# Most weight entries kept in the scratch as fp32 sums and split into hi and lo on the way into the ring

## The chip, the cores and the metric

The kernel runs on 1 core of a Trainium2 chip. The metric is the device time of one execution in microseconds (us). The time before is the median of 3 runs.

## The reference

The input is a linear attention over 8 batches of 576 tokens with 8 heads of 64, then a token-and-channel mixer and a second channel mixer with a normalization.

```python
q_s = softmax(q over d);  k_s = softmax(k over tokens)
x  = q_s @ (k_s^T v)                    # per head; x is [8, 576, 512]
u  = x + (relu(x^T @ w_tok1) @ w_tok2)^T
y  = u + relu(u @ w_ch1) @ w_ch2        # stage B: 512 -> 1536 -> 512
xn = (y - mean) / sqrt(var + 1e-6) * g_ln
out = y + relu(xn @ w_ch1c) @ w_ch2c    # stage C: 512 -> 2048 -> 512
```

All is float32. The kernel gets this accuracy from TensorE's f32r type with three products per pair: hi*hi, hi*lo and lo*hi, where hi is the rounded value and lo the rest.

## The kernel before

First comes an attention stage (A) of one step per batch, which leaves u in DRAM. Stages B and C then go over the 4,608 tokens in five supergroups each (10 positions); a position has 3 or 4 calls that mix in (7 entries each) and one that mixes out (21 or 28 entries). The 7 products of a call are those of a 2x2 block scheme with 7 in place of 8 products, so its weights are sums of blocks. An entry is one 128 x (2 x 2 x 256) piece of weights, hi and lo, of 512 KB, read from a DRAM scratch into a ring of 4, and TensorE does 12 matmuls with it. The scratch is filled by "units": POOL loads the raw weights, makes 4 sums, ACT rounds them to hi, POOL (in A) or VectorE (in B) makes lo, and POOL stores both. There are 12 units for stage B and 16 for C; eight are made during A and the others at entries listed in HI_AT, while stage B runs. The order of work on each engine is fixed by the program, and semaphores tie the engines.

Of the kernel before, what the change touches and what calls it, by code (L numbers as in the profile page):

```python
# [8 lines left out]
def mixer_kernel(nc, q, k, kT, v, w_tok1, w_tok2, w1b, w2b, g_ln, w1c, w2c, out):  # L9
    fp32, f32r = mybir.dt.float32, mybir.dt.float32r  # L10
    ALU, ACT, AX = mybir.AluOpType, mybir.ActivationFunctionType, mybir.AxisListType
    P = 128
# [35 lines left out]
    RW, RO = 4, 3  # L48
    NX = 2 * NSG

    CALLS = []
# [17 lines left out]
    HI_AT = {e: u for e, u in HI_AT.items() if u < U0["C"] + UNITS["C"]}  # L69

# [30 lines left out]
    ws_dram = {s: nc.dram_tensor(f"w_scratch_{s}", [ENTRIES[s], P, 2, 4 * P], fp32).ap() for s in "BC"}  # L101
# [10 lines left out]
    with ctx:  # L112
# [16 lines left out]
        w_ring = sb("w_ring", [P, RW, 2, 2, 2 * P], f32r)  # L129
        xn = sb("xn", [P, NC * 2 * NMAX], fp32)  # L130
        last_pair = sb("last_pair", [P, 4 * 2 * NMAX], fp32)
        with ExitStack() as u:
            w_op = sb("w_op", [P, 2, 8, 2 * P], fp32, u)
            w_out0 = sb("w_out0", [P, 7, 2, 2 * P], f32r, u)
# [40 lines left out]
        w_out = (w_out0, last_pair[:, 0:14 * 2 * P].bitcast(f32r).rearrange("p (q s f) -> p q s f", q=7, s=2))  # L175
# [40 lines left out]
        wp_stored = [sem(f"wp_stored{i}") for i in range(2)]  # L216
        w_in = [sem(f"w_in{i}") for i in range(RW)]
        x_in, x_sum, x_hi_made, x_lo_made = sem("x_in"), sem("x_sum"), sem("x_hi_made"), sem("x_lo_made")
# [35 lines left out]
        def units_stored(eng, n):  # L254

            eng.wait_ge(wp_stored[0], 16 * ((n + 1) // 2))
            eng.wait_ge(wp_stored[1], 16 * (n // 2))
# [17 lines left out]
        def _(sp):  # L275
# [54 lines left out]

            load_q(0, ST, first=True)
# [10 lines left out]
            for i in range(NB - 1):  # L342
                if i == NB // 2:
                    sp.wait_ge(u_stored, 16 * NC * 2)
                    for c in range(NC):
                        load_x(0, c)
                step(i, 2 if i < NB - 2 else 1)

            def load_entry(n):

                c = [c for c in CALLS if c.e0 <= n][-1]
                local = n - [x for x in CALLS if x.pos == c.pos][0].e0
                if c.sg == 0:
                    e = (n - c.e0) % c.epp
                    units = 2 * c.j + 2 if c.j >= 0 else HC[c.stage] + 2 * e + 2
                    units_stored(sp, U0[c.stage] + units)
# [22 lines left out]
            for n in range(RW):  # L379
                load_entry(n)  # L380
            step(NB - 1, 0)
            phase_a_over(sp)
            for c in CALLS:
                for n in range(7 * c.epp):
                    p, e = n // c.epp, n % c.epp
                    if c.e0 + n + RW < ALL_ENTRIES:
                        load_entry(c.e0 + n + RW)
# [17 lines left out]
        def _(pool):  # L405
            def load_unit(n):

                stage = "B" if n < U0["C"] else "C"
                m = n - U0[stage]
                if m < HC[stage]:  # L410
                    src, c, f = w1_v[stage], m % 2, m // 2 * 2 * P
                else:
                    src, c, f = w2_v[stage], m - HC[stage], 0
                wait(pool, wp_lo, 2 * (n - 1))
                dst = w_op[:, n % 2, :, :]
                pool.dma_start(dst[:, 0:8:7, :], src[:, 0, c, :, f:f + 2 * P]).then_inc(wp_in[n % 2], 16)
                pool.dma_start(dst[:, 5:7, :], src[:, 1, c, :, f:f + 2 * P]).then_inc(wp_in[n % 2], 16)

# [11 lines left out]
            def lo_unit(n):  # L430
                pool.wait_ge(wp_hi, n + 1)
                for lo, hi in ((0, 4), (4, 7)):
                    x = w_out[n % 2]
                    nc.gpsimd.tensor_tensor(x[:, lo:hi, 1, :], w_op[:, n % 2, lo:hi, :], x[:, lo:hi, 0, :],  # L434
                                            ALU.subtract).then_inc(wp_lo, 1)

            def store_unit(n):

                stage = "B" if n < U0["C"] else "C"
                m = n - U0[stage]  # L440
                if m < HC[stage]:
                    dst = ws_dram[stage][m // 2 * 7:m // 2 * 7 + 7, :, m % 2, :]
                else:
                    second = ws_dram[stage][7 * G1S[stage]:, :, :, :].rearrange("(q e) p k f -> q e p k f", q=7)
                    dst = second[:, (m - HC[stage]) // 2, :, m % 2, :]
                pool.wait_ge(wp_lo, 2 * (n + 1))
                pool.dma_start(dst.rearrange("q p f -> p q f"),
                               w_out[n % 2].rearrange("p q s f -> p q (s f)").bitcast(fp32)).then_inc(wp_stored[n % 2], 16)
# [39 lines left out]
            def step(i, later):  # L488
# [6 lines left out]
                if first:  # L495
                    sub_q(1, ST)
                    lo_q(1)
                    load_unit(0)
                    return
                load_unit(i)  # L500
                if later:
                    sub_q(i + 1, ST)
                sum_unit(i - 1)
                if later:
                    lo_q(i + 1)
                lo_unit(i - 1)
                store_unit(i - 1)

            batches(step)
            load_unit(NB)  # L510
            sum_unit(NB - 1)
            lo_unit(NB - 1)
            store_unit(NB - 1)
# [8 lines left out]
        def _(act):  # L522
# [24 lines left out]
            def hi_unit(n):  # L547
                act.wait_ge(wp_sum, 4 * (n + 1))
                wait(act, wp_stored[n % 2], 16 * (n // 2))
                nc.scalar.copy(w_out[n % 2][:, :, 0, :], w_op[:, n % 2, 0:7, :]).then_inc(wp_hi, 1)  # L550
# [21 lines left out]
            def step(i, later):  # L572
# [34 lines left out]
                if later == 0:  # L607
                    hi_unit(i - 1)
                    hi_x(0, 1)
                if later:  # L610
                    exp_q(i + 1, ST[0:2])
                for c in range(NC):
# [15 lines left out]
                    if later == 0 and c == 0:  # L628
                        hi_x(0, 2)
                    if later == 0 and c == 1:  # L630
                        hi_x(0, 3)
                if later:
                    hi_q(i + 1, ST[3:])
                if later and not first:
# [63 lines left out]
            hi_unit(NB - 1)  # L698
            for c in CALLS:
                if c.j >= 0:  # L700
                    last = c.j == G1S[c.stage] - 1
                    for p in range(7):
# [8 lines left out]
                        if c.e0 + p in HI_AT:  # L711
# [11 lines left out]
                else:  # L723
                    for n in range(7 * c.epp):
                        if n >= c.epp - 1:
                            hi_o(c, n // c.epp, n % c.epp)
                        if c.e0 + n in HI_AT:
# [9 lines left out]
        def _(dve):  # L737
# [101 lines left out]
            def lo_unit(n, part):  # L839
                lo, hi = ((0, 4), (4, 7))[part]  # L840
                dve.wait_ge(wp_hi, n + 1)
                x = w_out[n % 2]
                nc.vector.tensor_tensor(x[:, lo:hi, 1, :], w_op[:, n % 2, lo:hi, :], x[:, lo:hi, 0, :],
                                        ALU.subtract).then_inc(wp_lo, 1)

            def step(i, later):
# [36 lines left out]
                if later == 0:  # L883
                    inputs_over(dve)
                    lo_x(0, 0)
                    lo_x(0, 1)
                    sum_x(0, 1)
# [5 lines left out]
                for c in range(NC):  # L893
# [20 lines left out]
                    if later == 0 and c == 0:  # L914
                        lo_x(0, 2)
                        sum_x(0, 2)
                    if later == 0 and c == 1:
                        lo_x(0, 3)
                        lo_x(0, 4)
                    if later == 0 and c == 3:  # L920
                        lo_x(0, 5)
                        sum_x(0, 3)
                        lo_x(0, 6)
# [144 lines left out]
            for c in CALLS:  # L1068
                after = CALLS[c.index + 1] if c.index + 1 < len(CALLS) else None
                split = c.pos + 1 < NX and c.pos != NSG - 1  # L1070
                if c.j >= 0:
                    last = c.j == G1S[c.stage] - 1
                    for p in range(7):
# [4 lines left out]
                        for part in range(2):  # L1078
                            if c.e0 + p - 1 - part in HI_AT:
                                lo_unit(HI_AT[c.e0 + p - 1 - part], part)  # L1080
# [18 lines left out]
                else:  # L1099
                    for n in range(7 * c.epp):  # L1100
# [9 lines left out]
                        for part in range(2):  # L1110
                            if c.e0 + n - 1 - part in HI_AT:
                                lo_unit(HI_AT[c.e0 + n - 1 - part], part)
# [17 lines left out]
        def _(pe):  # L1130
# [162 lines left out]
            def product(c, p):  # L1293
# [70 lines left out]
```

## Time and profile before

| | before |
|---|---|
| time, median of 3 | 1565.81 us (1565.07 to 1571.12) |
| profiled execution | 1569.97 us, span 1568.2 us |
| PE busy | 1478.0 us (94%) |
| DVE busy | 1070.6 us (68%) |
| ACT busy | 698.6 us (45%) |
| POOL busy | 313.6 us (20%) |
| HBM read / written | 348.26 / 79.69 MB |
| ring loads, B / C | 210 / 280 of 512 KB |

PE is TensorE, DVE VectorE, ACT ScalarE, POOL GpSimd. A busy share is an average over stages with different limits. The chain that ended last is PE for 73% of the span, DMA for 10%, DVE for 8% and POOL for 4%.

### The profile page before, as it was taken

To read this page: it belongs to the slowest core of one execution; us is meant where nothing else is said; L and a number is where in the kernel's file an instruction comes from. 1 tells how busy PE (TensorE), PEld (TensorE's weight loads), DVE (VectorE), ACT (ScalarE), POOL (GpSimd) and SP (SyncE) were. 2 spreads that over 40 slices of the span, in tenths; PEclk is the share of its full clock that TensorE was granted. 3 is DMA by queue.
4 is the path that set the end of the run, shared out by engine and by line. 5 is a ranking of instruction groups with operands and counts; after the bars stand their busy time and mean duration, and the time that the engine had idled before them with its cause. 6 is when DMAs were issued, how large, how long until landed. Compare 5 with 4: busy or idle time off the path is not lost.

```text
span 1568.2 us, 19837 instructions
## 1 busy us (share of the span) xinstructions
PE 1478.0 (94%) x7584; PEld 1325.2 (85%) x7584; DVE 1070.6 (68%) x1165; ACT 698.6 (45%) x844; POOL 313.6 (20%) x315
## 2 busy tenths in 40 slices
PE   6998987798999999899989999999999999999998
PEld 5988886687788888788978888888888888889998
DVE  7887874387487486486596687568767856873276
ACT  5665654352363463363452453345345424532342
POOL 5587786313314314300000000000000000000000
PEclk9999998999999999999999999999999999999999
DMA  7899876989889989979758667776876686667765
GB/s 240 255 298 323 274 258 217 397 325 367 327 294 377 356 292 375 341 286 323 249 186 299 237 219 262 246 255 219 267 255 225 229 282 238 218 217 254 256 213 197
DMA packets 150334, 429.28 MB, mean 274 GB/s; under 512 B 14240, under 2 KB 43488, under 8 KB 150240
## 3 DMA queue, kind: packets, MB, share of 16 engines
q1 hardware_dynamic: 132768, 361.94, 67.1%
q0 software_dynamic: 17472, 66.07, 12.0%
q8 instruction: 61, 1.00, 0.3%
q14 instruction: 33, 0.27, 0.1%
HBM read 348.26 MB, written 79.69 MB: 273 GB/s over the span
## 4 chain that ended last, share of the span: by engine, by line
PE 73%; DMA 10%; DVE 8%; POOL 4%; issue 3%; ACT 1%; SPq 0%; DVEq 0%; ACTq 0%; POOLq 0%
PE ps L1135 24%; PE ps L1137 23%; PE ps L1136 23%; DMA w_ring<-w_scratch_B 7%; DMA qt<-q 3%; DVE q_sum L763 1%; POOL q_lo L464 1%; DVE x_lo L836 1%; DVE o_lo L984 1%; DVE q_den L771 1%; DVE qt L780 1%; POOL q_hi L464 1%; POOL last_pair L434 1%; PE ps L1170 1%; DVE ke L750 0%
## 5 line engine op out<-in xcount | busy, mean ns | idle before, releaser
L1135 PE MATMUL ps<-x_hi,w_ring 128*128 128x462 f32 (+1 forms) x980 | 370.6, 378 | 38.8 <-DMA w_ring<-w_scratch_B 18.7
L1135 PE MATMUL ps<-o_hi,w_ring 128*128 128x462 f32 (+1 forms) x980 | 366.0, 373 | 9.8 <-DVE o_lo L984 8.3
L1137 PE MATMUL ps<-x_hi,w_ring 128*128 128x462 f32 (+1 forms) x980 | 368.1, 376 | 0.0
L1136 PE MATMUL ps<-x_lo,w_ring 128*128 128x462 f32 (+1 forms) x980 | 367.8, 375 | 0.0
L1136 PE MATMUL ps<-o_lo,w_ring 128*128 128x462 f32 (+1 forms) x980 | 363.8, 371 | 0.0
L1137 PE MATMUL ps<-o_hi,w_ring 128*128 128x462 f32 (+1 forms) x980 | 363.8, 371 | 0.0
L676 ACT CAST o_hi<-h 128x924 fp32r<-128x924 f32 (+1 forms) x210 | 202.3, 963 | 252.0 <-PE ps L1137 222.7
L984 DVE TENSOR_TENSOR o_lo<-h,o_hi 128x924 fp32r<-128x924 f32 (+1 forms) x210 | 238.4, 1137 | 61.4 <-ACT o_hi L676 61.4
L1135 PEld LDWEIGHTS ps<-x_hi,w_ring 128*128 128x128 f32 x980 | 186.9, 191 | 70.2 <-issue 31.7
L1135 PEld LDWEIGHTS ps<-o_hi,w_ring 128*128 128x128 f32 x980 | 184.4, 188 | 39.7 <-issue 17.4
L954 DVE TENSOR_TENSOR h<-ps,h 128x924 f32<-128x924 f32 (+1 forms) x90 | 100.5, 1117 | 161.7 <-PE ps L1137 161.3
L1136 PEld LDWEIGHTS ps<-x_lo,w_ring 128*128 128x128 f32 x980 | 187.6, 191 | 21.1
L1137 PEld LDWEIGHTS ps<-x_hi,w_ring 128*128 128x128 f32 x980 | 186.7, 191 | 21.3
L655 ACT ACTIVATE h<-ps 128x924 f32<-128x924 f32 (+1 forms) x120 | 112.8, 940 | 203.9 <-PE ps L1137 203.9
L1137 PEld LDWEIGHTS ps<-o_hi,w_ring 128*128 128x128 f32 x980 | 184.3, 188 | 20.7
L1136 PEld LDWEIGHTS ps<-o_lo,w_ring 128*128 128x128 f32 x980 | 184.4, 188 | 20.2
L661 ACT ACTIVATE h<-h 128x924 f32<-128x924 f32 (+1 forms) x60 | 58.5, 975 | 184.2 <-DVE h L954 184.2
L996 DVE TENSOR_TENSOR res<-ps,res 128x924 f32<-128x924 f32 (+1 forms) x70 | 77.9, 1113 | 55.0 <-PE ps L1137 55.0
L836 DVE TENSOR_TENSOR x_lo<-xn,x_hi 128x924 fp32r<-128x924 f32 (+1 forms) x70 | 80.7, 1164 | 39.0 <-ACT x_hi L566 38.8
L566 ACT CAST x_hi<-xn 128x924 fp32r<-128x924 f32 (+1 forms) x70 | 66.4, 957 | 20.0 <-DVE xn L822 13.1
L676 ACT CAST o_hi<-last_pair 128x924 fp32r<-128x924 f32 (+1 forms) x35 | 33.8, 965 | 45.3 <-PE ps L1137 45.3
L984 DVE TENSOR_TENSOR o_lo<-last_pair,o_hi 128x924 fp32r<-128x924 f32 (+1 forms) x35 | 39.1, 1119 | 15.5 <-ACT o_hi L676 15.5
(140 smaller groups left out, 1837.2 us busy)
## 6 DMA issues: line engine op xcount, KB each, us to landing
w_ring<-w_scratch_C SPq DMA_DIRECT2D x280, 512.0 KB, 3.4
w_ring<-w_scratch_B SPq DMA_DIRECT2D x210, 512.0 KB, 5.4
w_scratch_C<-w_out POOLq DMA_DIRECT2D x8, 1792.0 KB, 10.5
w_scratch_C<-last_pair POOLq DMA_DIRECT2D x8, 1792.0 KB, 11.4
w_scratch_B<-w_out POOLq DMA_DIRECT2D x6, 1792.0 KB, 11.1
w_scratch_B<-last_pair POOLq DMA_DIRECT2D x6, 1792.0 KB, 9.0
kt<-kT SPq DMA_DIRECT2D x32, 288.0 KB, 5.9
u_scratch<-u_out SPq DMA_DIRECT2D x32, 288.0 KB, 3.1
```

Source lines behind the costliest of these rows:

```text
L464: nc.gpsimd.tensor_tensor(lo, qt[0:rows, t, :], q_hi[0:rows, t, :], ALU.subtract).then_inc(qlo_made, 1)
L566: nc.scalar.copy(x_hi[:, p, :, 0:n], x).then_inc(x_hi_made, 1)
L655: nc.scalar.activation(hidden(dst, c.j, c.n), bank[:, :, 0:c.n], func)\
L661: nc.scalar.activation(x, x, ACT.Relu).then_inc(relu_made, 1)
L676: nc.scalar.copy(o_hi[:, g % RO, :, 0:c.n], hidden((0, 1, 1, 2, 0, 3, 3)[p], e, c.n)).then_inc(o_hi_made, 1)
L836: nc.vector.tensor_tensor(x_lo[:, p, :, 0:n], x, x_hi[:, p, :, 0:n], ALU.subtract)\
L954: nc.vector.tensor_tensor(x, bank[:, :, 0:c.n], x, ALU.add).then_inc(taken["dve"], 1)
L984: nc.vector.tensor_tensor(o_lo[:, g % RO, :, 0:c.n], src, o_hi[:, g % RO, :, 0:c.n], ALU.subtract)\
L996: nc.vector.tensor_tensor(y, bank[:, :, 0:c.n], y, ALU.add).then_inc(taken["dve"], 1)
L1135: mm(dst, a_hi, b_hi, start=start, stop=False, skip_group_check=onto)
L1136: mm(dst, a_hi, b_lo, start=False, stop=False, skip_group_check=onto)
L1137: return mm(dst, a_lo, b_hi, start=False, stop=stop, skip_group_check=onto)
```

## The change

- Entries are of two kinds. "Raw" ones lie in the scratch as fp32 sums (256 KB): all of a mixing-in call but the last one of a position, and products 1, 3 and 5 of the others. They are loaded into a new buffer w_raw of 3; ACT rounds to hi and POOL subtracts for lo, both into the ring. The others (products 0, 2, 4, 6) stay as before. Of the entries of a position 26 of 42 are raw in stage B, 36 of 56 in C.
- Units 0 to 3 of B and 0 to 5 of C are not split at all any more; the others for their products 0, 2, 4 and 6 alone.
- SyncE issues the unit loads instead of POOL.
- In the last step of A the copies of u come ahead of the preparation of x on ACT, and of the larger part of it on DVE; the rounding of unit 6 comes behind them. Some HI_AT entries move from (0, 4, 8, 12, ...) to (3, 6, 9, 12, ...).

```diff
-    HI_AT = {e: UNITS_A + i for i, e in enumerate((0, 4, 8, 12, 27, 36))}
+    HI_AT = {e: UNITS_A + i for i, e in enumerate((3, 6, 9, 12, 27, 36))}
...
+    RAW_P, SPLIT_P = (1, 3, 5), (0, 2, 4, 6)
+    def as_is(stage, j, p):
+        return 0 <= j < G1S[stage] - 1 or p in RAW_P
...
+    SPLIT_AT = [[] for _ in ENTRY]
+    at = 0
+    for n in RAWS:
+        second = ENTRY[max(n - RW, 0)].call.j < 0
+        at = max(at, (n if ENTRY[n].call.j < 0 else ENTRY[n].call.e0) - 1 if second else n - RW)
+        if n >= RR:
+            SPLIT_AT[at].append(n)
...
+        w_raw = sb("w_raw", [P, RR, 2, 2 * P], fp32)
...
@@ sync: load_entry
-                if n >= RW:
-                    sp.wait_ge(ent, n - RW + 1)
-                sp.dma_start(w_ring[:, n % RW, :, :, :].rearrange("p k s f -> p k (s f)").bitcast(fp32),
-                             ws_dram[c.stage][local]).then_inc(w_in[n % RW], 16)
+                if x.raw:
+                    wait(sp, wr_lo, x.turn - RR + 1)
+                    sp.dma_start(w_raw[:, x.turn % RR, :, :], wr_dram[c.stage][RAW_NO[c.stage][x.key]])\
+                      .then_inc(wr_in[x.turn % RR], 16)
+                else:
+                    wait(sp, ent, n - RW + 1)
+                    sp.dma_start(w_ring[:, n % RW, :, :, :].rearrange("p k s f -> p k (s f)").bitcast(fp32),
+                                 ws_dram[c.stage][SPLIT_NO[c.stage][x.key]]).then_inc(w_in[n % RW], 16)
...
@@ gpsimd
+            def lo_raw(n):
+                pool.wait_ge(wr_hi, ENTRY[n].turn + 1)
+                nc.gpsimd.tensor_tensor(w_ring[:, n % RW, :, 1, :], w_raw[:, ENTRY[n].turn % RR, :, :],
+                                        w_ring[:, n % RW, :, 0, :], ALU.subtract).then_inc(wr_lo, 1)
...
-            for n in range(NB, U0["C"] + UNITS["C"]):
-                sum_unit(n)
-                if n + 1 < U0["C"] + UNITS["C"]:
-                    load_unit(n + 1)
-                store_unit(n)
+            for n in range(RR):
+                lo_raw(n)
+            for n in range(ALL_ENTRIES):
+                if n == 1:
+                    lo_unit(NB - 1)
+                    store_split(NB - 1)
+                for m in SPLIT_AT[n]:
+                    lo_raw(m)
+                if n + 1 in HI_AT:
+                    sum_unit(HI_AT[n + 1])
+                    store_sums(HI_AT[n + 1])
+                if n - 3 in HI_AT and split_unit(HI_AT[n - 3]):
+                    store_split(HI_AT[n - 3])
...
@@ scalar
+            def hi_raw(n):
+                x = ENTRY[n]
+                act.wait_ge(wr_in[x.turn % RR], 16 * (x.turn // RR + 1))
+                wait(act, ent, n - RW + 1)
+                nc.scalar.copy(w_ring[:, n % RW, :, 0, :], w_raw[:, x.turn % RR, :, :]).then_inc(wr_hi, 1)
...
-            hi_unit(NB - 1)
+            hi_unit(NB - 2)
+            for n in range(RR):
+                hi_raw(n)
+            for p in (2, 3):
+                hi_x(0, p)
...
@@ tensor: product
-                    pe.wait_ge(w_in[n % RW], 16 * (n // RW + 1))
+                    if ENTRY[n].raw:
+                        pe.wait_ge(wr_lo, ENTRY[n].turn + 1)
+                    else:
+                        pe.wait_ge(w_in[n % RW], 16 * ENTRY[n].turn)
```

## Rows read from the trace of the kernel before

**Rows 1.** Windows: start:end and length, busy us (xcount) by engine, clock, DMA share, GB/s.

```profile
core 0: us, PE busy (x) PEld busy (x) DVE busy (x) ACT busy (x) POOL busy (x), PEclk, DMA share, GB/s
...
400.00:500.00 100.00, 95.89 (x447) 82.85 (x446) 74.21 (x67) 47.03 (x48) 30.65 (x32) 1.00 0.93 341
...
1200.00:1400.00 200.00, 199.29 (x949) 177.93 (x948) 147.37 (x139) 89.04 (x96) 0.00 (x0) 1.00 0.69 234
```

**Rows 2.** TensorE's waits (total, times, longest us): after 370 us, then before 282 us.

```profile
PE ps L1135 <- DMA w_ring<-w_scratch_B: 12.0, 15, 1.9
...
PE ps L1135 <- DVE o_lo L984: 8.3, 10, 2.5
...
PE ps L1135 <- DVE u_out L909: 6.3, 5, 3.9
PE ps L1191 <- POOL q_hi L464: 5.8, 7, 1.5
PE ps L1135 <- DVE h L954: 5.0, 1, 5.0
```

**Rows 3.** POOL's groups by shape: 280 to 780 us (first two), then 0 to 250.

```profile
L423 POOL TENSOR_TENSOR w_op<-w_op 128x256 f32<-128x256 f32 x18 | 24.4, 1355 | 12.5 <-DMA w_op<-w2b 9.4 <-DMA w_op<-w1c 1.9 <-DMA w_op<-w2c 0.7
...
L424 POOL TENSOR_TENSOR w_op<-w_op 128x256 f32<-128x256 f32 x18 | 13.2, 736 | 0.0
...
L464 POOL TENSOR_TENSOR q_lo<-qt,q_hi 128x512 fp32r<-128x512 f32 x32 | 43.0, 1354 | 33.7 <-ACT q_hi L537 33.7
```

More of the change, by code:

```diff
@@ L47, in mixer_kernel @@
     U0 = {"B": 0, "C": UNITS["B"]}
-    RW, RO = 4, 3
+    RW, RO, RR = 4, 3, 3
     NX = 2 * NSG
@@ L69, in mixer_kernel, with split_unit, splits @@
     HI_AT = {e: u for e, u in HI_AT.items() if u < U0["C"] + UNITS["C"]}
+    RAW_P, SPLIT_P = (1, 3, 5), (0, 2, 4, 6)
+    def as_is(stage, j, p):
+        return 0 <= j < G1S[stage] - 1 or p in RAW_P
+    LOCAL = {s: [(j, p, e) for j in list(range(G1S[s])) + [-1] for p in range(7) for e in range(1 if j >= 0 else EPP[s])]
+             for s in "BC"}
+    RAW_NO = {s: {x: n for n, x in enumerate(x for x in LOCAL[s] if as_is(s, *x[:2]))} for s in "BC"}
+    SPLIT_NO = {s: {x: n for n, x in enumerate(x for x in LOCAL[s] if not as_is(s, *x[:2]))} for s in "BC"}
+    Entry = namedtuple("Entry", "call p e key raw turn")
+    ENTRY = []
+    raws, in_slot = 0, [0] * RW
+    for c in CALLS:
+        for p in range(7):
+            for e in range(c.epp):
+                raw = as_is(c.stage, c.j, p)
+                slot = len(ENTRY) % RW
+                in_slot[slot] += not raw
+                ENTRY.append(Entry(c, p, e, (c.j, p, e), raw, raws if raw else in_slot[slot]))
+                raws += raw
+    RAWS = [n for n, x in enumerate(ENTRY) if x.raw]
+    def split_unit(n):
+        stage = "B" if n < U0["C"] else "C"
+        return not 0 <= n - U0[stage] < HC[stage] - 2
+    def splits(n):
+        return sum(split_unit(m) for m in range(n))
+    SPLIT_AT = [[] for _ in ENTRY]
[5 more added lines that the diff above has]
+            SPLIT_AT[at].append(n)
     def end(c, q):
@@ L100, in mixer_kernel @@
     y_dram = nc.dram_tensor("y_scratch", [C, T], fp32).ap()
-    ws_dram = {s: nc.dram_tensor(f"w_scratch_{s}", [ENTRIES[s], P, 2, 4 * P], fp32).ap() for s in "BC"}
+    ws_dram = {s: nc.dram_tensor(f"w_scratch_{s}", [len(SPLIT_NO[s]), P, 2, 4 * P], fp32).ap() for s in "BC"}
+    wr_dram = {s: nc.dram_tensor(f"w_sums_{s}", [len(RAW_NO[s]), P, 2, 2 * P], fp32).ap() for s in "BC"}
     kT_v = kT.rearrange("b (c p) s -> b p c s", p=P)
@@ L133, in mixer_kernel @@
             w_op = sb("w_op", [P, 2, 8, 2 * P], fp32, u)
-            w_out0 = sb("w_out0", [P, 7, 2, 2 * P], f32r, u)
+            w_out0 = sb("w_out0", [P, len(SPLIT_P), 2, 2 * P], f32r, u)
             w_end = sb("w_end", [P, 8], fp32, u)
@@ L173, in mixer_kernel @@
         s_lo = sb("s_lo", [P, 2 * NMAX], f32r)
-        w_out = (w_out0, last_pair[:, 0:14 * 2 * P].bitcast(f32r).rearrange("p (q s f) -> p q s f", q=7, s=2))
+        w_out = (w_out0, last_pair[:, 0:len(SPLIT_P) * 4 * P].bitcast(f32r).rearrange("p (q s f) -> p q s f", s=2, f=2 * P))
         h_last = last_pair[:, :].rearrange("p (i c n) -> p i c n", i=4, c=2)
@@ L215, in mixer_kernel @@
         wp_sum, wp_hi, wp_lo = sem("wp_sum"), sem("wp_hi"), sem("wp_lo")
-        wp_stored = [sem(f"wp_stored{i}") for i in range(2)]
+        wp_sums_stored = [sem(f"wp_sums_stored{i}") for i in range(2)]
+        wp_split_stored = [sem(f"wp_split_stored{i}") for i in range(2)]
         w_in = [sem(f"w_in{i}") for i in range(RW)]
+        wr_in = [sem(f"wr_in{i}") for i in range(RR)]
+        wr_hi, wr_lo = sem("wr_hi"), sem("wr_lo")
         x_in, x_sum, x_hi_made, x_lo_made = sem("x_in"), sem("x_sum"), sem("x_hi_made"), sem("x_lo_made")
@@ L254, in units_stored @@
         def units_stored(eng, n):
-            eng.wait_ge(wp_stored[0], 16 * ((n + 1) // 2))
-            eng.wait_ge(wp_stored[1], 16 * (n // 2))
+            eng.wait_ge(wp_sums_stored[0], 16 * ((n + 1) // 2))
+            eng.wait_ge(wp_sums_stored[1], 16 * (n // 2))
+            if splits(n) > 0:
+                eng.wait_ge(wp_split_stored[0], 16 * ((splits(n) + 1) // 2))
+            if splits(n) > 1:
+                eng.wait_ge(wp_split_stored[1], 16 * (splits(n) // 2))
         def inputs_over(eng):
@@ L329, in load_x, with load_unit @@
                   .then_inc(x_in, 16)
+            def load_unit(n):
+                stage = "B" if n < U0["C"] else "C"
+                m = n - U0[stage]
+                if m < HC[stage]:
+                    src, c, f = w1_v[stage], m % 2, m // 2 * 2 * P
+                else:
+                    src, c, f = w2_v[stage], m - HC[stage], 0
+                if n >= 2:
+                    sp.wait_ge(wp_sums_stored[n % 2], 16 * (n // 2))
+                    if split_unit(n - 2):
+                        sp.wait_ge(wp_lo, splits(n - 1))
+                dst = w_op[:, n % 2, :, :]
+                sp.dma_start(dst[:, 0:8:7, :], src[:, 0, c, :, f:f + 2 * P]).then_inc(wp_in[n % 2], 16)
+                sp.dma_start(dst[:, 5:7, :], src[:, 1, c, :, f:f + 2 * P]).then_inc(wp_in[n % 2], 16)
             load_q(0, ST, first=True)
@@ L346, in _ @@
                         load_x(0, c)
+                load_unit(i)
                 step(i, 2 if i < NB - 2 else 1)
             def load_entry(n):
-                c = [c for c in CALLS if c.e0 <= n][-1]
-                local = n - [x for x in CALLS if x.pos == c.pos][0].e0
+                x = ENTRY[n]
+                c = x.call
                 if c.sg == 0:
-                    e = (n - c.e0) % c.epp
-                    units = 2 * c.j + 2 if c.j >= 0 else HC[c.stage] + 2 * e + 2
-                    units_stored(sp, U0[c.stage] + units)
-                if n >= RW:
-                    sp.wait_ge(ent, n - RW + 1)
-                sp.dma_start(w_ring[:, n % RW, :, :, :].rearrange("p k s f -> p k (s f)").bitcast(fp32),
-                             ws_dram[c.stage][local]).then_inc(w_in[n % RW], 16)
+                    units_stored(sp, U0[c.stage] + (2 * c.j + 2 if c.j >= 0 else HC[c.stage] + 2 * x.e + 2))
+                if x.raw:
[6 more added lines that the diff above has]
+                                 ws_dram[c.stage][SPLIT_NO[c.stage][x.key]]).then_inc(w_in[n % RW], 16)
             def load_res(pos, c):
@@ L377, in store @@
                   .then_inc(y_stored if c.stage == "B" else out_stored, 16)
-            for n in range(RW):
+            AHEAD = [[] for _ in range(ALL_ENTRIES + 1)]
+            for n, x in enumerate(ENTRY):
+                free = n - RW if not x.raw else max(RAWS[x.turn - RR] - 2, 0) if x.turn >= RR else -1
+                AHEAD[max(free, -1) + 1].append(n)
+            load_unit(NB - 1)
+            for n in AHEAD[0]:
                 load_entry(n)
             step(NB - 1, 0)
+            load_unit(NB)
             phase_a_over(sp)
@@ L385, in _ @@
                     p, e = n // c.epp, n % c.epp
-                    if c.e0 + n + RW < ALL_ENTRIES:
-                        load_entry(c.e0 + n + RW)
+                    for m in AHEAD[c.e0 + n + 1]:
+                        load_entry(m)
+                    if c.e0 + n == 3:
+                        load_unit(NB + 1)
+                    if c.e0 + n - 3 in HI_AT and HI_AT[c.e0 + n - 3] + 2 < U0["C"] + UNITS["C"]:
+                        load_unit(HI_AT[c.e0 + n - 3] + 2)
                     if c.pos == 0 and c.j == 0 and p in (0, 2, 4, 6):
@@ L405, in _ @@
         def _(pool):
[L406 to L417, printed above, removed]
             def sum_unit(n):
@@ L430, in lo_unit @@
             def lo_unit(n):
[L431 to L437, printed above, removed]
+                pool.wait_ge(wp_hi, splits(n) + 1)
+                x = w_out[splits(n) % 2]
+                nc.gpsimd.tensor_tensor(x[:, :, 1, :], w_op[:, n % 2, 0:7:2, :], x[:, :, 0, :], ALU.subtract)\
+                  .then_inc(wp_lo, 1)
@@ L439, in store_unit, with where @@
+            def where(n):
                 stage = "B" if n < U0["C"] else "C"
                 m = n - U0[stage]
-                if m < HC[stage]:
-                    dst = ws_dram[stage][m // 2 * 7:m // 2 * 7 + 7, :, m % 2, :]
-                else:
-                    second = ws_dram[stage][7 * G1S[stage]:, :, :, :].rearrange("(q e) p k f -> q e p k f", q=7)
-                    dst = second[:, (m - HC[stage]) // 2, :, m % 2, :]
-                pool.wait_ge(wp_lo, 2 * (n + 1))
-                pool.dma_start(dst.rearrange("q p f -> p q f"),
-                               w_out[n % 2].rearrange("p q s f -> p q (s f)").bitcast(fp32)).then_inc(wp_stored[n % 2], 16)
+                return (stage, m // 2, m % 2, 0) if m < HC[stage] else (stage, -1, m % 2, (m - HC[stage]) // 2)
@@ new lines, in store_sums @@
+            def store_sums(n):
+                stage, j, k, e = where(n)
+                at = RAW_NO[stage][j, 0 if j >= 0 and not split_unit(n) else RAW_P[0], 0]
+                if not split_unit(n):
+                    dst, src = wr_dram[stage][at:at + 7, :, k, :], w_op[:, n % 2, 0:7, :]
+                elif j >= 0:
+                    dst, src = wr_dram[stage][at:at + len(RAW_P), :, k, :], w_op[:, n % 2, 1:7:2, :]
+                else:
+                    second = wr_dram[stage][at:, :, :, :].rearrange("(q e) p k f -> q e p k f", q=len(RAW_P))
+                    dst, src = second[:, e, :, k, :], w_op[:, n % 2, 1:7:2, :]
+                pool.wait_ge(wp_sum, 4 * (n + 1))
+                pool.dma_start(dst.rearrange("q p f -> p q f"), src).then_inc(wp_sums_stored[n % 2], 16)
@@ new lines, in store_split @@
+            def store_split(n):
+                stage, j, k, e = where(n)
+                at = SPLIT_NO[stage][j, SPLIT_P[0], 0]
+                if j >= 0:
+                    dst = ws_dram[stage][at:at + len(SPLIT_P), :, k, :]
+                else:
+                    second = ws_dram[stage][at:, :, :, :].rearrange("(q e) p k f -> q e p k f", q=len(SPLIT_P))
+                    dst = second[:, e, :, k, :]
+                pool.wait_ge(wp_lo, splits(n) + 1)
+                pool.dma_start(dst.rearrange("q p f -> p q f"),
+                               w_out[splits(n) % 2].rearrange("p q s f -> p q (s f)").bitcast(fp32))\
+                  .then_inc(wp_split_stored[splits(n) % 2], 16)
@@ L497, in step @@
                     lo_q(1)
-                    load_unit(0)
                     return
-                load_unit(i)
                 if later:
@@ L503, in step @@
                 sum_unit(i - 1)
+                store_sums(i - 1)
                 if later:
                     lo_q(i + 1)
-                lo_unit(i - 1)
-                store_unit(i - 1)
+                if split_unit(i - 1):
+                    lo_unit(i - 1)
+                    store_split(i - 1)
             batches(step)
-            load_unit(NB)
             sum_unit(NB - 1)
-            lo_unit(NB - 1)
-            store_unit(NB - 1)
-            for n in range(NB, U0["C"] + UNITS["C"]):
-                sum_unit(n)
-                if n + 1 < U0["C"] + UNITS["C"]:
-                    load_unit(n + 1)
-                store_unit(n)
+            store_sums(NB - 1)
+            for n in range(RR):
[11 more added lines that the diff above has]
+                    store_split(HI_AT[n - 3])
         @block.scalar
@@ L547, in hi_unit @@
             def hi_unit(n):
+                at = splits(n)
                 act.wait_ge(wp_sum, 4 * (n + 1))
-                wait(act, wp_stored[n % 2], 16 * (n // 2))
-                nc.scalar.copy(w_out[n % 2][:, :, 0, :], w_op[:, n % 2, 0:7, :]).then_inc(wp_hi, 1)
+                wait(act, wp_split_stored[at % 2], 16 * (at // 2))
+                nc.scalar.copy(w_out[at % 2][:, :, 0, :], w_op[:, n % 2, 0:7:2, :]).then_inc(wp_hi, 1)
+            def hi_raw(n):
+                x = ENTRY[n]
+                act.wait_ge(wr_in[x.turn % RR], 16 * (x.turn // RR + 1))
+                wait(act, ent, n - RW + 1)
+                nc.scalar.copy(w_ring[:, n % RW, :, 0, :], w_raw[:, x.turn % RR, :, :]).then_inc(wr_hi, 1)
             def hi_x(pos, p):
@@ L606, in step @@
                     exp_k(i + 1, ST[2:3])
-                if later == 0:
-                    hi_unit(i - 1)
-                    hi_x(0, 1)
                 if later:
@@ L628, in step @@
                     if later == 0 and c == 0:
-                        hi_x(0, 2)
-                    if later == 0 and c == 1:
-                        hi_x(0, 3)
+                        hi_x(0, 1)
                 if later:
                     hi_q(i + 1, ST[3:])
-                if later and not first:
+                if later and not first and split_unit(i - 1):
                     hi_unit(i - 1)
@@ L710, in _ @@
                             relu(c, 5)
-                        if c.e0 + p in HI_AT:
+                        for n in SPLIT_AT[c.e0 + p]:
+                            hi_raw(n)
+                        if c.e0 + p == 1:
+                            hi_unit(NB - 1)
+                        if c.e0 + p in HI_AT and split_unit(HI_AT[c.e0 + p]):
                             hi_unit(HI_AT[c.e0 + p])
@@ L726, in _ @@
                             hi_o(c, n // c.epp, n % c.epp)
-                        if c.e0 + n in HI_AT:
+                        for m in SPLIT_AT[c.e0 + n]:
+                            hi_raw(m)
+                        if c.e0 + n in HI_AT and split_unit(HI_AT[c.e0 + n]):
                             hi_unit(HI_AT[c.e0 + n])
@@ L837, in lo_x, with lo_unit @@
                   .then_inc(x_lo_made, 1)
[L839 to L844, printed above, removed]
+            def lo_unit(n):
+                dve.wait_ge(wp_hi, splits(n) + 1)
+                x = w_out[splits(n) % 2]
+                nc.vector.tensor_tensor(x[:, :, 1, :], w_op[:, n % 2, 0:7:2, :], x[:, :, 0, :], ALU.subtract)\
+                  .then_inc(wp_lo, 1)
             def step(i, later):
@@ L882, in step @@
                       .then_inc(rlo_made, 1)
[L883 to L887, printed above, removed]
                 if first:
@@ L914, in step @@
                     if later == 0 and c == 0:
[L915 to L923, printed above, removed]
+                        inputs_over(dve)
+                        lo_x(0, 0)
+                if later == 0:
+                    lo_x(0, 1)
+                    sum_x(0, 1)
+                    lo_x(0, 2)
+                    sum_x(0, 2)
+                    lo_x(0, 3)
+                    lo_x(0, 4)
+                    lo_x(0, 5)
+                    sum_x(0, 3)
+                    lo_x(0, 6)
                 if later == 2:
@@ L1077, in _ @@
                             take(c, p)
-                        for part in range(2):
-                            if c.e0 + p - 1 - part in HI_AT:
-                                lo_unit(HI_AT[c.e0 + p - 1 - part], part)
+                        if c.e0 + p - 1 in HI_AT and split_unit(HI_AT[c.e0 + p - 1]):
+                            lo_unit(HI_AT[c.e0 + p - 1])
                         if NSG - 1 <= c.pos < NX - 1 and c.j < 3:
@@ L1109, in _ @@
                             relu_t1(CALLS[c.index - 1])
-                        for part in range(2):
-                            if c.e0 + n - 1 - part in HI_AT:
-                                lo_unit(HI_AT[c.e0 + n - 1 - part], part)
+                        if c.e0 + n - 1 in HI_AT and split_unit(HI_AT[c.e0 + n - 1]):
+                            lo_unit(HI_AT[c.e0 + n - 1])
                         if split and n == c.epp:
@@ L1305, in product @@
                     n = c.e0 + p * c.epp + e
-                    pe.wait_ge(w_in[n % RW], 16 * (n // RW + 1))
+                    if ENTRY[n].raw:
+                        pe.wait_ge(wr_lo, ENTRY[n].turn + 1)
+                    else:
+                        pe.wait_ge(w_in[n % RW], 16 * ENTRY[n].turn)
                     if c.j == 0:
```

## The prediction

> Where the change acts, the kernel is bound by TensorE with small gaps, not by the DMA as such. From 1200 to 1400 us TensorE is busy 199.3 of 200 us and the ring keeps up at 234 GB/s; from 400 to 500 us it is busy 95.9 of 100 at 341 GB/s [rows 1]. After 370 us it waits 12.0 us for the ring's loads and 8.3 us for o_lo; before 282 us, 6.3 us for u_out, 5.8 us for q_lo's halves and 5.0 us for an h at the seam of stages A and B [rows 2].
>
> Removed: 310 of 490 ring loads halve (-79 MB), unit stores shrink, POOL loses its load issues and half or all of the lo parts of a unit. I credit 12 us of ring waits in stage B, 4 us in stage A from the lighter POOL and DMA, and 6 us at the seam, where u copies no longer stand behind unit work [rows 2].
>
> Added: 310 casts on ACT (about 0.55 us each by its column rate; ACT is at 45%) and 310 subtractions of 128x512 on POOL, which took 1.35 us as q_lo; a 128x256 sum took 0.74 us as second of a unit and 1.36 us as the first, so contention adds some 0.6 us and more [rows 3]. An entry lasts about 2.55 us, so POOL keeps up, but four sums and a store (4 to 7 us) fall between subtractions, against some 10 us of ring lead. I charge 8 us for misses, mostly in the first call, where a sum comes every third entry.
>
> Sum: 1565.8 - 12 - 4 - 6 + 8 = 1551.8 us. As part of the ring waits may turn into waits for POOL, I forecast 1555 us, with a range of 1539 to 1577.
>
> Strongest way to the other side: POOL, now in the chain of most TensorE entries, starves behind a VectorE that is busy 147 of 200 us [rows 1]; stage C, which has no gaps today, loses 0.1 us on each of its 180 raw entries (18 us), and stage B gives its credit of 12 us back: 1551.8 + 18 + 12, about 1582 us.
>
> Chances: faster by over 0.5% 0.53, within 0.5% 0.25, slower by over 0.5% 0.22.

## The result and the profile after

The change makes the kernel slower by 3%.

| | before | after |
|---|---|---|
| time, median | 1568.46 us (4 runs) | 1617.29 us (4 runs, 1614.92 to 1623.24) |
| ratio to before | | 1.0304, 95% interval 1.0272 to 1.0335 |
| span of the profiled execution | 1568.2 us | 1613.1 us |
| DVE / POOL busy | 1070.6 / 313.6 us | 1161.8 / 735.5 us |
| moved by DMA | 429.28 MB | 331.83 MB |

The page of the kernel after: busy time and instructions by engine, then three of its costliest groups (busy, mean ns | idle before, releaser).

```profile
PE 1485.2 (92%) x7584; PEld 1327.5 (82%) x7584; DVE 1161.8 (72%) x1139; ACT 832.6 (52%) x1144; POOL 735.5 (46%) x575
...
L540 POOL TENSOR_TENSOR w_ring<-w_raw,w_ring 128x512 fp32r<-128x512 f32 x310 | 476.8, 1542 | 734.3 <-ACT w_ring L657 732.1
...
L1093 DVE TENSOR_TENSOR o_lo<-h,o_hi 128x924 fp32r<-128x924 f32 (+1 forms) x210 | 275.4, 1317 | 45.3 <-ACT o_hi L778 45.1
...
L1063 DVE TENSOR_TENSOR h<-ps,h 128x924 f32<-128x924 f32 (+1 forms) x90 | 100.3, 1115 | 135.8 <-PE ps L1244 134.8
```

The DMA does what was wanted, 97 MB less. But VectorE executes 26 instructions fewer and is busy 91 us longer. Its subtraction for o_lo, which took 1137 ns before, takes 1317 ns; its addition from PSUM (L1063) takes 1115 ns, as before (1117).

The same two stretches of the kernel after, against [rows 1]:

```profile
core 0: us, PE busy (x) PEld busy (x) DVE busy (x) ACT busy (x) POOL busy (x), PEclk, DMA share, GB/s
...
400.00:500.00 100.00, 94.46 (x442) 82.33 (x441) 63.96 (x50) 50.42 (x64) 55.31 (x46) 1.00 0.71 244
...
1200.00:1400.00 200.00, 195.64 (x922) 172.79 (x922) 151.38 (x128) 112.57 (x144) 75.64 (x48) 1.00 0.53 174
```

In stage C TensorE got 199.3 us of work into 200 us before and now 195.6. TensorE's waits in the kernel after, against [rows 2] (total, times, longest us), first after 282 us, then before it:

```profile
PE ps L1242 <- DVE o_lo L1093: 41.6, 39, 3.5
PE ps L1242 <- ACT h L757: 12.1, 4, 4.9
...
PE ps L1242 <- DMA w_ring<-w_scratch_B: 3.2, 6, 0.9
...
PE ps L1242 <- POOL w_ring L540: 1.8, 2, 0.9
```

```profile
PE ps L1242 <- DVE qT_lo L918: 16.6, 6, 8.3
...
PE ps L1242 <- POOL w_ring L540: 11.0, 1, 11.0
PE ps L1298 <- POOL q_hi L557: 5.8, 7, 1.5
```

The wait for the ring's loads is nearly gone (after 290 us it was 18.9 us and is now 3.2), and the wait for u_out too. In their place stand o_lo (8.3 to 41.6 us), qT_lo in stage A (3.0 to 16.6) and POOL's split of the first entry (11.0). TensorE hardly ever waits for POOL later on. It also waits longer for an h: 12.1 us for ACT's, where it was 0.9.

Half of the wait for o_lo (20.7 of 41.6 us) falls in positions 2 to 4, where it was 0.3 us. VectorE's o_lo on h in these three positions, in the kernel after and the kernel before:

```profile
L1093 DVE TENSOR_TENSOR o_lo<-h,o_hi 128x924 fp32r<-128x924 f32 x63 | 88.6, 1418 | 12.1 <-ACT o_hi L778 11.9
```

```profile
L984 DVE TENSOR_TENSOR o_lo<-h,o_hi 128x924 fp32r<-128x924 f32 x63 | 71.9, 1145 | 10.7 <-ACT o_hi L676 10.7
```

How o_lo comes late is seen in VectorE's timeline of the kernel after, at the start of a mixing-out call in stage C (start us, us, operation):

```profile
1103.89 1.12 DVE L1093 TENSOR_TENSOR o_lo<-h,o_hi 128x924 fp32r<-128x924 f32 x1
1104.95 1.12 DVE L1093 TENSOR_TENSOR o_lo<-last_pair,o_hi 128x924 fp32r<-128x924 f32 x1
1105.99 2.22 DVE L1070 SCALAR_TENSOR_TENSOR last_pair<-last_pair 128x924 f32<-128x924 f32 x1
1108.14 2.21 DVE L1093 TENSOR_TENSOR o_lo<-h,o_hi 128x924 fp32r<-128x924 f32 x1
1110.27 1.11 DVE L948 TENSOR_TENSOR x_lo<-xn,x_hi 128x924 fp32r<-128x924 f32 x1
1111.30 2.21 DVE L1093 TENSOR_TENSOR o_lo<-h,o_hi 128x924 fp32r<-128x924 f32 x1
1113.44 2.20 DVE L942 TENSOR_TENSOR xn<-xn 128x924 f32<-128x924 f32 x1
1115.56 1.11 DVE L1105 TENSOR_TENSOR res<-ps,res 128x924 f32<-128x924 f32 x1
```

And POOL's timeline of the same stretch:

```profile
1105.51 1.72 POOL L540 TENSOR_TENSOR w_ring<-w_raw,w_ring 128x512 fp32r<-128x512 f32 x1 [14.51 <-ACT w_ring L657]
1108.04 1.33 POOL L540 TENSOR_TENSOR w_ring<-w_raw,w_ring 128x512 fp32r<-128x512 f32 x1 [0.81 <-ACT w_ring L657]
1110.56 1.98 POOL L540 TENSOR_TENSOR w_ring<-w_raw,w_ring 128x512 fp32r<-128x512 f32 x1 [1.19 <-ACT w_ring L657]
1113.07 1.59 POOL L540 TENSOR_TENSOR w_ring<-w_raw,w_ring 128x512 fp32r<-128x512 f32 x1 [0.54 <-ACT w_ring L657]
```

Four VectorE operations with two SBUF inputs each meet one of POOL's subtractions and take 2.2 us in place of 1.11. The second one shows how: it starts at 1108.14, POOL is done at 1108.04 + 1.33 = 1109.37, and 1109.37 + 1.11 = 1110.48 is about its end (1108.14 + 2.21 = 1110.35). VectorE has no gap here to absorb 4 x 1.1 us.

The second loss lies in stage A. SyncE's timeline, step of batch 6, in the kernel after:

```profile
184.72 10.34 SPq L371 DMA_DIRECT2D u_scratch<-u_out  x4
200.12 0.55 SPq L396 DMA_DIRECT2D w_op<-w2b  x1
200.71 0.59 SPq L397 DMA_DIRECT2D w_op<-w2b  x1
201.36 0.42 SPq L336 DMA_DIRECT2D ke<-k  x1
201.88 1.30 SPq L349 DMA_DIRECT2D qt<-q  x1
```

and POOL's timeline, the lo part of unit 4, and then VectorE's, with its idle time before the piece in brackets:

```profile
197.65 2.40 POOL L501 TENSOR_TENSOR w_out<-w_op,w_out 128x1024 fp32r<-128x1024 f32 x1
```

```profile
209.81 0.69 DVE L869 TENSOR_REDUCE q_max<-qt 128x8 f32<-128x512 f32 x1 [9.44 <-DMA qt<-q]
```

SyncE is free at 195.06, but stands at the load of unit 6 until POOL has made the lo part of unit 4 (197.65 + 2.40 = 200.05); the q loads of the next batch queue behind it, and VectorE idles 9.44 us.

A ledger of all kernels, from their profiled executions. A position ends where VectorE's last addition into res of that position starts (us; the first column is that moment, the others are differences):

| kernel | position 1 ends at | positions 2 to 5 | positions 6 to 9 | position 10 |
|---|---|---|---|---|
| before | 385.9 | 463.9 | 574.7 | 139.4 |
| after | 403.5 | 475.2 | 590.7 | 139.4 |
| after, narrow POOL subtraction | 397.0 | 444.5 | 573.9 | 139.4 |
| before, with POOL subtractions in C | 385.9 | 468.1 | 584.9 | 139.4 |
| after, unit loads behind | 388.4 | 476.8 | 591.0 | 139.4 |
| after, raw entries first | 398.8 | 475.1 | 590.8 | 139.4 |
| before, with memsets in C | 386.7 | 465.2 | 573.6 | 139.4 |
| after, narrow and loads behind | 377.8 | 445.2 | 573.7 | 139.4 |

Positions 2 to 5 of the three kernels with the old weight path (463.9, 468.1, 465.2) show a scatter of some 4 us; the other columns repeat within about 1 us where nothing was changed. Positions are numbered from 1; the kernel normalizes the next x during positions 5 to 9.

### The profile page after: what moved, and what is told of

Its sections match the earlier page's. It is cut to its first block, busy times and chain, and to the rows that moved or that the text cites. A ratio compares the mean times of both kernels' runs of the same rounds, so it can differ in the third digit from the quotient of the medians.

```text
span 1613.1 us, 20825 instructions
## 1 busy us (share of the span) xinstructions
PE 1485.2 (92%) x7584; PEld 1327.5 (82%) x7584; DVE 1161.8 (72%) x1139; ACT 832.6 (52%) x1144; POOL 735.5 (46%) x575
## 2 busy tenths in 40 slices
DMA packets 155623, 331.83 MB, mean 206 GB/s; under 512 B 14529, under 2 KB 54529, under 8 KB 155521
## 4 chain that ended last, share of the span: by engine, by line
PE 62%; DVE 17%; issue 7%; DMA 5%; ACT 4%; POOL 4%; SPq 1%; DVEq 0%; ACTq 0%; POOLq 0%
PE ps L1242 20%; PE ps L1244 19%; PE ps L1243 19%; DVE o_lo L1093 3%; DVE x_lo L948 3%; DMA qt<-q 2%; DMA w_ring<-w_scratch_B 2%; DVE xn L942 1%; PE ps L1266 1%; DVE h L1079 1%; PE ps L1357 1%; DVE res L1105 1%; POOL w_ring L540 1%; DVE h L1063 1%; ACT o_hi L778 1%
## 5 line engine op out<-in xcount | busy, mean ns | idle before, releaser
L540 POOL TENSOR_TENSOR w_ring<-w_raw,w_ring 128x512 fp32r<-128x512 f32 x310 | 476.8, 1542 | 734.3 <-ACT w_ring L657 732.1
L1242 PE MATMUL ps<-o_hi,w_ring 128*128 128x462 f32 (+1 forms) x980 | 369.3, 377 | 45.0 <-DVE o_lo L1093 41.6
L1242 PE MATMUL ps<-x_hi,w_ring 128*128 128x462 f32 (+1 forms) x980 | 370.6, 378 | 35.0 <-ACT h L757 12.1
L1093 DVE TENSOR_TENSOR o_lo<-h,o_hi 128x924 fp32r<-128x924 f32 (+1 forms) x210 | 275.4, 1317 | 45.3 <-ACT o_hi L778 45.1
L657 ACT CAST w_ring<-w_raw 128x512 fp32r<-128x512 f32 x310 | 189.8, 613 | 65.8 <-PE ps L1244 46.1
L1244 PEld LDWEIGHTS ps<-o_hi,w_ring 128*128 128x128 f32 x980 | 185.3, 189 | 20.4
L1063 DVE TENSOR_TENSOR h<-ps,h 128x924 f32<-128x924 f32 (+1 forms) x90 | 100.3, 1115 | 135.8 <-PE ps L1244 134.8
L948 DVE TENSOR_TENSOR x_lo<-xn,x_hi 128x924 fp32r<-128x924 f32 (+1 forms) x70 | 85.0, 1226 | 33.4 <-ACT x_hi L673 33.2
```

The lines of the kernel that those rows point to most:

```text
L540: nc.gpsimd.tensor_tensor(w_ring[:, n % RW, :, 1, :], w_raw[:, ENTRY[n].turn % RR, :, :], w_ring[:, n % RW, :, 0, :], ALU.subtract).then_i ...
L657: nc.scalar.copy(w_ring[:, n % RW, :, 0, :], w_raw[:, x.turn % RR, :, :]).then_inc(wr_hi, 1)
L948: nc.vector.tensor_tensor(x_lo[:, p, :, 0:n], x, x_hi[:, p, :, 0:n], ALU.subtract)\
L1063: nc.vector.tensor_tensor(x, bank[:, :, 0:c.n], x, ALU.add).then_inc(taken["dve"], 1)
L1093: nc.vector.tensor_tensor(o_lo[:, g % RO, :, 0:c.n], src, o_hi[:, g % RO, :, 0:c.n], ALU.subtract)\
L1242: mm(dst, a_hi, b_hi, start=start, stop=False, skip_group_check=onto)
```

## Experiments

**The subtraction on POOL made narrow.**

```diff
+                w = 2 * P if n < RW else 4
-                nc.gpsimd.tensor_tensor(w_ring[:, n % RW, :, 1, :], w_raw[:, ENTRY[n].turn % RR, :, :],
-                                        w_ring[:, n % RW, :, 0, :], ALU.subtract).then_inc(wr_lo, 1)
+                nc.gpsimd.tensor_tensor(w_ring[:, n % RW, :, 1, 0:w], w_raw[:, ENTRY[n].turn % RR, :, 0:w],
+                                        w_ring[:, n % RW, :, 0, 0:w], ALU.subtract).then_inc(wr_lo, 1)
```

> The kernel after, with POOL's subtraction of the raw entries cut from 128x512 to 128x8 elements from the fifth entry on; the casts on ACT, the loads, all waits and the order stay. It leaves out nearly all of the lo part of the raw weights. Theory A (VectorE's operations with two SBUF inputs and POOL's subtractions hold each other up, and so o_lo comes late): the five positions that prepare a normalized x (the last of stage B and four of stage C), which take 120.9 and 147.7 us each in the kernel after against 113.4 and 143.4 to 144.5 before, fall back to 113 to 115 and 143.5 us, o_lo takes 1.12 us instead of 1.32 us, and the whole takes about 1580 us (1572 to 1588), as the seam between the stages stays as it is. Theory B (the casts of the raw entries on ACT stand ahead of the casts of the hidden values, and these make o_lo late): the positions stay at 147.7 us and the whole is over 1605 us.

Measured: 1559.75 us, ratio to before 0.9913 (0.9889 to 0.9937). Position 5 takes 114.4 us, positions 6 to 9 take 143.4 to 143.6 us. Its o_lo group and TensorE's wait for it after 290 us:

```profile
L1094 DVE TENSOR_TENSOR o_lo<-h,o_hi 128x924 fp32r<-128x924 f32 (+1 forms) x210 | 234.7, 1119 | 75.2 <-ACT o_hi L779 74.8
```

```profile
PE ps L1243 <- DVE o_lo L1094: 11.4, 18, 2.3
```

Theory A holds and theory B falls: the 310 casts on ACT are all there, and positions 6 to 9 are back at their time. The size was missed by 20 us, since the expectation counted the relief of positions 5 to 9 alone. Positions 2 to 4, which prepare no normalized x, come down from 354.4 us after the change (115.8 to 120.6 each) to 330.1, with o_lo at 1130 ns instead of 1418 and TensorE's wait for it at 5.5 us instead of 20.7. Against the 350.5 us before the change this means that the subtractions cost these three positions 24.3 us, of which the lighter DMA hid 20.4.

The edit takes two things away at once: VectorE's contention, and the length of the subtraction itself (1542 to 407 ns) in the chain from ACT over POOL to TensorE. That TensorE waited only 12.8 us for POOL in the kernel after speaks for the first; the next run puts contention alone to the test, in stage C. In stage B no run does.

**POOL subtractions added to the kernel before, in stage C.**

```diff
+            for c in CALLS:
+                for m in range(7 * c.epp):
+                    if c.stage == "C" and (0 <= c.j < G1S["C"] - 1 or m // c.epp in (1, 3, 5)):
+                        pool.wait_ge(ent, c.e0 + m - RW + 1)
+                        wait(pool, spare_made, spares)
+                        spare = w_out0[:, 4:7, :, :].bitcast(fp32)
+                        nc.gpsimd.tensor_tensor(spare[:, 2, :, :].bitcast(f32r), spare[:, 0, :, :], spare[:, 1, :, :], ALU.subtract)\
+                          .then_inc(spare_made, 1)
+                        spares += 1
```

> The kernel before, with 180 subtractions of 128x512 on POOL added in stage C, on spare memory, at the entries that are raw in the kernel after; nobody waits for them and nothing else is changed. Theory A (contention between POOL and VectorE): the four positions of stage C that prepare the next x take some 3 to 4.5 us more each, from 143.4 to about 147.5 us, the last position stays at 139.4 us, and the whole is 12 to 18 us slower than before (about 1582 us). Theory B (ACT's casts, or the new link from ACT over POOL to TensorE): no change, within 2 us of the kernel before.

Measured: 1582.55 us, ratio 1.0062 (1.0042 to 1.0082), about 10 us. The four middle positions take 146.0 to 146.5 us each; from the end of position 5 to that of position 9 it is 584.9 against 574.7 us. Position 10 stays at 139.4 us, though o_lo is stretched there too (1217 ns, 1107 before). VectorE's o_lo on h in stage C (900 to 1600 us, by shape), where the kernel before had 1117 ns, and the h additions from PSUM:

```profile
L996 DVE TENSOR_TENSOR o_lo<-h,o_hi 128x924 fp32r<-128x924 f32 x84 | 112.1, 1334 | 23.0 <-ACT o_hi L688 23.0
...
L966 DVE TENSOR_TENSOR h<-ps,h 128x924 f32<-128x924 f32 x30 | 33.5, 1117 | 27.2 <-PE ps L1149 27.2
```

So operations that nobody waits for cost some 2.5 us a position by contention alone, 10.2 us for the four; the expected 3 to 4.5 us was too high. In the kernel after it is 16.0 us for the four. It is not that its subtractions fall on o_lo more: o_lo takes 1233 ns there and 1334 here. They fall on VectorE's later operations on h (L1083 and L1087 take 1479 ns, 1113 here), and TensorE waits 5.1 us for h and s_lo in these positions, besides 8.2 us for o_lo (5.8 here). Whether the remaining 6 us come from where the subtractions fall or from the chain over ACT and POOL was not tried.

**Memsets in their place.**

```diff
-                        nc.gpsimd.tensor_tensor(spare[:, 2, :, :].bitcast(f32r), spare[:, 0, :, :], spare[:, 1, :, :], ALU.subtract)\
+                        nc.gpsimd.memset(spare, 0.0)\
```

> The kernel before with 180 memsets of 128x1536 on POOL added in stage C, at the same places as the 180 subtractions of the earlier run and, by the 0.53 us of a memset of 128x512 in the kernel before, about as long (1.45 us); they read nothing. Theory A, in the form that only POOL's reads stand in the way of a VectorE operation with two SBUF inputs: no VectorE operation is stretched, the four middle positions of stage C stay at 143.4 us, and the whole stays within 2 us of the kernel before. Rival: any long POOL operation that touches SBUF does it; then the positions go to 146.3 us again and the whole is about 10 us slower.

Measured: 1571.29 us, ratio 0.9991 (0.9973 to 1.0008). POOL's group after 860 us, and VectorE's o_lo in 900 to 1600 us:

```profile
L529 POOL MEMSET w_out<- 128x1536 f32 x174 | 240.9, 1384 | 447.2 <-PE ps L1149 447.2
```

```profile
L996 DVE TENSOR_TENSOR o_lo<-h,o_hi 128x924 fp32r<-128x924 f32 x84 | 93.9, 1117 | 34.6 <-ACT o_hi L688 34.6
```

A POOL operation of nearly the same length (1384 against 1463 ns) that reads nothing stretches nothing. So it is the reading of SBUF that does it, not POOL's work as such or its writing.

**Unit loads behind the loads of the step.**

```diff
                     load_kT(i + 2)
+                if later >= 1:
+                    load_unit(i)
                 for c in range(NC):
                     wait_u(sp, i, 2 * c)
...
-                load_unit(i)
                 step(i, 2 if i < NB - 2 else 1)
```

> The kernel after, with the unit loads on SyncE moved behind the loads of k, q, v and kT of the same step of stage A. If the 9.4 us in which VectorE waited for q in the step of batch 6 come from SyncE standing at the unit load until POOL had made the lo part of unit 4, that wait goes, the last step of stage A begins some 6 us earlier and the whole takes about 1611 us. If the q load is late for another reason (DMA load or the order of transposes), the wait stays and so does the time, 1617 us.

Measured: 1600.03 us, ratio to before 1.0174 (1.0152 to 1.0196), thus 1.3% better than the kernel after (1.0304); position 1 ends 15.1 us earlier. TensorE's waits before 290 us:

```profile
PE ps L1243 <- POOL w_ring L541: 11.9, 2, 11.0
...
PE ps L1243 <- DVE qT_lo L919: 2.8, 1, 2.8
```

The wait for qT_lo falls from 16.6 to 2.8 us, and VectorE's waits for q in stage A from 28.6 us (18.8 before the change) to 10.1. The direction is as expected, the size more than double, since the unit loads delayed q in other steps too, not in the step of batch 6 alone (18.5 us of these waits went, that step's was 9.4). TensorE's first entry of stage B now starts at 249.0 us, ahead of the 252.6 us before the change.

**The first raw entries split ahead of the unit work.**

```diff
@@ gpsimd: step
+                if i == NB - 1:
+                    for n in range(RR):
+                        lo_raw(n)
                 if split_unit(i - 1):
                     lo_unit(i - 1)
...
             store_sums(NB - 1)
-            for n in range(RR):
-                lo_raw(n)
...
@@ scalar
-            hi_unit(NB - 2)
             for n in range(RR):
                 hi_raw(n)
+            hi_unit(NB - 2)
```

> The kernel after, with the first three raw entries split on ACT and POOL ahead of the hi and lo parts of unit 6 and the sums of unit 7, instead of behind them. If the 11.0 us for which TensorE waits for w_ring at the start of stage B come from the order on POOL, TensorE starts its first entry at about 256 instead of 264.5 us and the whole is 5 to 10 us faster than the kernel after, about 1609 us. If the wait only moves on to the later units (entries 3 and up), the gain is under 2 us.

Measured: 1613.2 us, ratio to before 1.0268 (1.0238 to 1.0299), whose interval meets that of the kernel after. TensorE starts at 254.6 instead of 264.5 us, but position 1 ends only 4.6 us earlier. Its waits before 290 us:

```profile
PE ps L1243 <- ACT h L758: 8.5, 1, 8.5
...
PE ps L1243 <- POOL w_ring L540: 2.4, 1, 2.4
```

Most of the wait moved on, to ACT, which in its program order stands at a raw cast until that entry is loaded (5.5 us there), before it empties the second bank. This was a small part of the loss.

**Both large costs undone at once.** The edits of the narrow subtraction and of the unit loads behind, together.

> The kernel after with two things undone at once: the unit loads on SyncE behind the loads of q, k, v and kT (alone: 1600 us), and POOL's subtraction of the raw entries cut to 128x8 from the fifth entry on (alone: 1560 us; nearly all of the lo part of the raw weights is left out). If the two costs are separate, the gains add up: first position over at about 382 us instead of 403.5, positions 2 to 10 in 1158 us, the whole about 1543 us (1538 to 1549), 1.8% faster than the kernel before; that is what halved loads and lighter units are worth when nothing is paid for them. If they cover the same wait, the whole stays at 1555 us or more.

Measured: 1541.08 us, ratio 0.9809 (0.9775 to 0.9844), against 1543 expected. The costs are nearly separate (54.1 us by the first edit alone and 13.2 by the second, 72.7 by both), and together they are the whole turn: from the last row of the ledger to the second it is 25.7 us in position 1, 30.0 in positions 2 to 5 and 17.0 in 6 to 9, 72.7 us in all, of which the kernel before lies 27.8 us above the last row and the kernel after 44.9 us above the kernel before.

## Why the prediction was wrong

The forecast was 1555 us (1539 to 1577), the kernel takes 1617.29 us. With the costs taken away the gains come to some 28 us, where 22 were credited; but the two largest costs were no terms of the sum. Below, a position runs from VectorE's last addition into its result to the next such; there are ten, five in stage B and five in stage C. Mean durations and position times are from the profiled executions.

**The main cause: what costs time is that POOL's 310 new subtractions hold up VectorE, not that VectorE holds up POOL.** The step that failed is the price of these subtractions. The prediction took contention to lengthen POOL's operations (from 0.74 to 1.36 us for a sum), found POOL fast enough all the same, and charged 8 us for late ring entries; what they cost VectorE it put at nothing, without a reason. In the traces TensorE waits for POOL's part of the ring only 12.8 us in all, 11.0 of it once. What it waits for is o_lo from VectorE, 41.6 us where it was 8.3, because VectorE's operations with two SBUF inputs go from 1.11 to 2.2 us when they meet a POOL subtraction. With that subtraction cut from 128x512 to 128x8 elements, which leaves out most of the lo part of the raw weights, and all else as in the kernel after, the kernel took 1559.75 us, 57.5 us less (0.9913 of the kernel before in place of 1.0304); positions 2 to 5 went from 475.2 to 444.5 us and 6 to 9 from 590.7 to 573.9 us. That edit also makes POOL's link to TensorE shorter. So 180 such subtractions were added to stage C of the kernel before, with nobody waiting for them: it became 0.6% slower (584.9 against 574.7 us in positions 6 to 9), while 180 memsets of about the same length did nothing (573.6 us). This shows 10 of the 16 to 17 us of positions 6 to 9 to be contention alone. In stage B, where the loss was larger, contention rests on the traces (o_lo in positions 2 to 4 at 1418 ns, 1145 before and 1130 with the narrow subtraction) and no run separates it from POOL's length.

The Trainium skill, "SBUF — State Buffer", section "Who interferes with whom", says that a VectorE instruction with two SBUF inputs contends with a GpSimd instruction that reads SBUF and not with one that only writes it, and its section "Summary: rules for kernel authors" that the second one to issue fully blocks until the first finishes. The traces agree on the first two points: 1.11 to 2.2 us with the subtraction, 1117 ns with the memset; and additions with one input in PSUM stay at 1115 ns. In the timeline of the kernel after a VectorE operation that began 0.1 us behind a POOL subtraction of 1.33 us took 2.21 us, its own 1.11 us behind POOL's end; one exception to the last point stands in the last section.

**The other side was named with the wrong mechanism, and its sum for stage C was nearly right by luck.** The prediction's strongest rival had POOL starve behind VectorE and lose 18 us of stage C, 0.1 us on each of 180 entries. Positions 6 to 9 lose 16.0 us, but 3.2 to 4.3 us each, and position 10, with 36 raw entries like the others, loses nothing. In stage C the positions that lose prepare the next x at the same time: there VectorE works without gaps when the mixing out begins, and four doubled operations reach TensorE. In position 10 VectorE was busy only 67 of 139 us before the change, and contention is absorbed: with the subtractions added to the kernel before, o_lo there rose from 1107 to 1217 ns and the position stayed at 139.4 us. Preparing x is not what decides, though: positions 2 to 4 of stage B do not do it and lose most, 24.3 us, seen only with the subtraction made narrow (354.4 to 330.1 us), since the lighter DMA hides it against the 350.5 us before. For stage B the rival took back only the credit of 12 us; it lost 17.6 us in position 1 and 11.3 in positions 2 to 5.

**The unit loads on SyncE were counted as a relief of POOL alone.** Here the step that failed is "4 us in stage A from the lighter POOL and DMA". SyncE waits in program order, and each step's unit load now stands ahead of the loads of k and q. In the step of batch 6 it held SyncE for 5 us, until POOL had made a lo part, and VectorE stood 9.44 us without q. With the unit loads moved behind the step's loads the kernel took 1600.03 us and position 1 ended 15.1 us earlier. So stage A lost about 15 us by an order of loads, which covered its gain: with that order mended TensorE begins stage B at 249.0 instead of 252.6 us, though it still waits 11.0 us for POOL.

With both undone, the narrow subtraction and the loads behind, the kernel took 1541.08 us (0.9809): these two costs are more than the whole loss.

**The seam: the u copies do come free, but the first entry then waits for POOL.** The prediction credited 6 us. The waits for u_out are gone, but TensorE's first entry of stage B starts at 264.5 us instead of 252.6, part of it by the late q, and the last 11.0 us because POOL first makes the lo part of unit 6 and the sums of unit 7. With the first three entries split ahead of these, TensorE started at 254.6 us, but position 1 ended only 4.6 us earlier.

**The DMA relief was right in kind and too small.** The prediction credited 12 us of ring waits in stage B. With the narrow subtraction, positions 2 to 5 take 444.5 us against 463.9 before: about 19 us, with a scatter of some 4 us.

**The casts on ACT were free in stage C, as assumed, and not quite in stage B.** They took 613 ns each, estimated at 0.55 us; with the narrow subtraction position 6 takes 143.6 us with them and 144.5 without. But ACT stands at a cast until its entry is loaded, and TensorE's wait for an h from ACT went from 0.9 to 12.1 us, all of it in positions 1 to 4; 4.7 us of it stay with the narrow subtraction.

The sum as it should have stood, in position ends: gains of about 28 us (8 in position 1, 19 in 2 to 5, 1 in 6 to 9), against 73 us for the two costs, gives the 44.9 us by which the profiled execution grew.

## What to carry to other kernels

Before work is given to an idle POOL, look at what VectorE does at that moment. In this kernel a POOL subtraction with two SBUF inputs (1.3 us) added up to 1.1 us to a VectorE operation with two SBUF inputs, and that reached the time wherever VectorE had no gaps and TensorE waited for its result. A low busy share of POOL (20% before) and a moderate one of VectorE (68%) over the span say nothing on this. When a load moves to another queue, compare what it waits for with what stands behind it in that queue, not its own cost.

## What was not expected of the hardware

- Both engines are held up in the same run: VectorE's o_lo rose from a mean of 1137 to 1317 ns, and of POOL's 310 subtractions the median took 1.30 us and the mean 1.54. The longest took 8.24 us by its record:

```profile
816.40 8.24 POOL L540 TENSOR_TENSOR w_ring<-w_raw,w_ring 128x512 fp32r<-128x512 f32 x1 [12.89 <-ACT w_ring L657]
```

It began beside a VectorE operation, and six more of VectorE's followed, each begun before the one ahead of it had ended and each at its usual 1.11 us; POOL came through only at VectorE's first gap, of 0.11 us at 823.51. So an engine that waits can be overtaken. In the timeline from 1103 to 1116 us, by contrast, POOL got in between VectorE operations that followed each other as closely; what decides it no run shows.

- A POOL operation that only writes is free for VectorE: 174 memsets of 128x1536 with a mean of 1384 ns left o_lo at 1117 ns.
- 97 MB less by DMA were worth some 19 us in positions 2 to 5, where the DMA engines were 0.86 busy before, and 1 us in positions 6 to 9, at 0.71. Costs of 73 us stood against a saving of 28 in all.
